# Two chained MoE-style layers in split float32: more float32 out-products, ten last steps on GpSimd, new engine orders, no spare matmuls

**Profiler page.** One profiled execution on the slowest core, in us unless ns is written; L12 is line 12 of the kernel. 1 busy time (PEld: TensorE's weight loads), 2 busy tenths in 40 slices (PEclk: granted clock), 3 DMA queues, 4 the chain that ended last, 5 costly groups with the idle time before them and its releaser, 6 DMA issues. The chain is left out here.

```text
span 1201.9 us, 17842 instructions
## 1 busy us (share of the span) xinstructions
PE 1186.5 (99%) x5145; PEld 963.2 (80%) x5145; DVE 1160.7 (97%) x1784; ACT 1065.5 (89%) x1980; POOL 1072.9 (89%) x829
## 2 busy tenths in 40 slices
PE   8999999999999999999999999999999999999998
PEld 6778888888888888888888888888888888888754
DVE  7999999999999999999999999999999999998898
ACT  7888899898998988989998899889999899888886
POOL 5989989898998989999898998999989899898874
PEclk9999999999999999999999999999999999999999
DMA  4400000000000000010000000000000000000010
GB/s 147 152 2 10 1 23 1 23 10 23 1 1 24 9 23 1 1 32 1 22 1 15 17 2 23 1 23 10 1 23 1 23 1 1 14 1 14 1 44 13
DMA packets 11313, 22.02 MB, mean 18 GB/s; under 512 B 1744, under 2 KB 3152, under 8 KB 11216
## 3 DMA queue, kind: packets, MB, share of 16 engines
q1 hardware_dynamic: 10928, 20.89, 5.9%
q10 hardware_dynamic: 288, 0.01, 0.0%
HBM read 14.60 MB, written 6.29 MB: 17 GB/s over the span
## 5 line engine op out<-in xcount | busy, mean ns | idle before, releaser
L525 POOL TENSOR_TENSOR den<-den,sqr 128x512 f32<-128x512 f32 x246 | 360.7, 1466 | 92.3 <-ACT den L499 91.1
L599 POOL TENSOR_TENSOR g_lo<-g,g_hi 128x512 fp32r<-128x512 f32 x246 | 319.4, 1298 | 7.9 <-ACT g_hi L605 7.9
L492 POOL TENSOR_TENSOR g_lo<-r,g_hi 128x512 fp32r<-128x512 f32 x235 | 309.9, 1319 | 1.7 <-ACT g_hi L605 1.3
L605 ACT ACTIVATE g_hi<-g 128x512 fp32r<-128x512 f32 x246 | 155.9, 634 | 54.9 <-PE y1b_acc L385 47.1
L529 ACT ACTIVATE rsq<-den 128x512 f32<-128x512 f32 x246 | 155.0, 630 | 45.6 <-POOL den L525 42.7
L519 DVE SCALAR_TENSOR_TENSOR num<-h,monic,num 128x512 f32<-128x512 f32 x246 | 184.6, 751 | 8.2
L513 DVE SCALAR_TENSOR_TENSOR num<-h,monic,sqr 128x512 f32<-128x512 f32 x246 | 183.2, 745 | 0.0
L552 DVE SCALAR_TENSOR_TENSOR h<-num,monic,h 128x512 f32<-128x512 f32 x238 | 178.3, 749 | 0.2
L478 DVE SCALAR_TENSOR_TENSOR r<-r,h 128x512 f32<-128x512 f32 x235 | 160.4, 683 | 14.2 <-ACT r L471 13.4
L545 DVE SCALAR_TENSOR_TENSOR den<-den,h 128x512 f32<-128x512 f32 x238 | 161.9, 680 | 1.0 <-ACT h L541 0.9
L574 DVE SCALAR_TENSOR_TENSOR g<-den,h 128x512 f32<-128x512 f32 x238 | 161.1, 677 | 0.2
(11 more groups left out here) (182 smaller groups left out, 2886.8 us busy)
## 6 DMA issues: line engine op xcount, KB each, us to landing
stage_w<-w_pack SPq DMA_DIRECT2D x16, 448.0 KB, 3.4
raw_a<-x_a SPq DMA_DIRECT2D x16, 259.0 KB, 3.2
out<-y_a SPq DMA_DIRECT2D x16, 256.0 KB, 2.0
out<-y_b SPq DMA_DIRECT2D x16, 128.0 KB, 2.3
raw_b<-x_b SPq DMA_DIRECT2D x14, 129.5 KB, 2.7
r<-w_pack SPq DMA_DIRECT2D x4, 96.0 KB, 2.0
raw_b<-x_b SPq DMA_DIRECT2D x4, 65.5 KB, 4.6
y_a<-w_pack SPq DMA_DIRECT2D x2, 96.0 KB, 2.3
```

The lines of the kernel that those rows point to most:

```text
L492: eng.tensor_tensor(g1_lo[t % 2][:, :], gated(t)[:, :], f32(g1_hi[t % 2][:, :]), ALU.subtract).then_inc(S["g1lo"], 1)
L525: eng.tensor_tensor(den_of(t), den_of(t), sqr_of(t), ALU.add).then_inc(S["den_sum"], 1)
L599: eng.tensor_tensor(g2_lo[t % 2][:, :], g2[t % 2][:, :], f32(g2_hi[t % 2][:, :]), ALU.subtract).then_inc(S["g2lo"], 1)
L605: return eng.activation(dst, src, ACT.Copy)
```

**Starting point.**

- measured time, median of 3: 1201.98 us
- profiled execution, its own time: 1204.0 us
- its span: 1201.9 us
- TensorE busy: 1186.5 us (99%)
- VectorE busy: 1160.7 us (97%)
- ScalarE busy: 1065.5 us (89%)
- GpSimd busy: 1072.9 us (89%)
- TensorE busy from 200 to 1100 us: 900.00 of 900.00 us
- TensorE busy from 20 to 60 us, and from 60 to 130 us: 37.45 of 40, 68.84 of 70 us
- TensorE busy from 1170 to 1185 us, and from 1185 to 1195 us: 14.79 of 15, 9.48 of 10 us

**Computes.**

```python
# x: 2 x 4096 x 192, weight: 8 heads x 7 taps; two layers, each d_model 192, d_ff 2048
w = softmax(weight)                                   # per head
x = causal_conv(x, w)                                 # 7 taps, per head, -> 8192 x 192
# layer 1
h = x @ w_in;  g = h * clip(h + 3, 0, 6) / 6;  x = g @ w_out
# layer 2
h = x @ w_in2
P = a[0] + a[1]*h + a[2]*h**2 + a[3]*h**3
Q = 1 + abs(b[0])*abs(h) + abs(b[1])*h**2
out = (P / (Q + 1e-6)) @ w_out2
```

**Change tried.** The float32 tiles go from nine to eleven and the last steps on GpSimd from four to ten. Six of the float32 weight tiles now land in the unused columns of the weight staging buffers, and their load is issued one block earlier. The spare matmuls between the last out-products are gone, and all 24 warming matmuls are of full size. The orders and lags of most stages change (those of START, TURN and END are shown; RAMP and MIDDLE have swaps of the same kind, RAMP ends at 28 and not 30, END begins at 259 and not 258). The small operations on the coefficients of P move from START to BEGIN, and c0 and c1 are made by one operation. In two functions the order of the waits changes.

```diff
 START = {
-    "vector": [("monic_side", 5), ("monic_safe", 6), ("monic_inverse", 7), ("monic_c2", 8), ("gate1", 0), ("monic_ratio", 9),
-             ("monic_c01", 10), ("monic_scale", 11), ("conv_b1", AHEAD, (2, 2, 2, 3, 5, 6, 7), 1), ("g1lo", 1),
-             ("conv_a", AHEAD, (0, 3, 5, 7, 8, 10))],
+    "vector": [("gate1", 0), ("conv_b1", AHEAD, (2, 2, 2, 3, 5, 6, 7), 1), ("g1lo", 1),
+             ("conv_a", AHEAD, (2, 3, 5, 7, 8, 10))],
...
 END = {
-    "vector": [("num2", 1), ("g_neg", 2), ("num1", 1), ("x2b_lo", SUM1, 8), ("newton", 1), ("g_first", 1),
-             ("x2b_res", SUM1, 3), ("g2lo", 2), ("y2b_sum", SUM2, -2)],
-    "gpsimd": [("den_sum", 0), ("g2lo", 2), ("x2a_lo", SUM1, 4), ("g_neg", 2)],
+    "vector": [("g_neg", 2), ("num2", 0), ("x2b_lo", SUM1, 9), ("num1", 1), ("newton", 1), ("g_first", 1),
+             ("x2b_res", SUM1, 2), ("g2lo", 2), ("y2b_sum", SUM2, -2)],
+    "gpsimd": [("den_sum", 0), ("x2a_lo", SUM1, 4), ("g2lo", 2), ("g_neg", 2)],
...
 TURN = {
-    "tensor": [("out2", 6), ("in2", 1)],
+    "tensor": [("out2", 5), ("in2", 0)],
...
-START_END, RAMP_END, END_AT = 12, 30, 258
+START_END, RAMP_END, END_AT = 12, 28, 259
...
-FULL = (2, 3, 5, 6, 8, 9, 11, 12, 14)
-LAST_STEP_GPSIMD = (3, 6, 9, 12)
-KEEP = {4: 3, 3: 3, 2: 2}
+FULL = (2, 3, 5, 6, 7, 9, 10, 11, 12, 13, 14)
+LAST_STEP_GPSIMD = (2, 3, 5, 6, 7, 9, 10, 11, 12, 13)
+KEEP = {}
...
-        spent = [r1[0], r1[1], y_a[0], raw_a[1], x2b_rest]
-        w_full = {t: spent[i // 2][:, i % 2 * (DA + DB):(i % 2 + 1) * (DA + DB)] for i, t in enumerate(full)}
+        D = DA + DB
+        spent = [st[:, BLK:BLK + 2 * D] for st in stage_w] + [r1[0], r1[1], y_a[0], raw_a[1], x2b_rest]
+        w_full = {t: spent[i // 2][:, i % 2 * D:(i % 2 + 1) * D] for i, t in enumerate(full)}
+        in_stage = full[:2 * W_STAGES]
...
             if t in full:
-                eng.wait_ge(d_w_full, 16 * len(full))
                 wait_g(eng, t)
+                if t in in_stage:
+                    eng.wait_ge(d_w_stage, 16 * len(in_stage))
+                else:
+                    eng.wait_ge(d_w_full, 16 * (len(full) - len(in_stage)))
...
         def g_neg(eng, t):
             if (t in on_gpsimd) != (eng is nc.gpsimd):
                 return
-            eng.wait_ge(S["newton"], t + 1)
-            eng.wait_ge(S["g_first"], t + 1)
+            if eng is nc.gpsimd:
+                eng.wait_ge(S["less_two"], gpsimds(t))
             if t - 2 in full:
                 eng.wait_ge(S["n2_done"], t - 1)
             else:
                 after(eng, S["g2lo"], splits(t - 2))
+            eng.wait_ge(S["newton"], t + 1)
+            eng.wait_ge(S["g_first"], t + 1)
             if eng is nc.gpsimd:
-                eng.wait_ge(S["less_two"], gpsimds(t))
...
         def store_y(eng, k):
+            if k == NB - 3:
+                load_w_full(eng, in_stage, d_w_stage, ("w_in_done", 2 * n_chunks), ("w_out_done", 2 * n_chunks))
             if k == NB - 2:
-                load_w_full(eng)
+                load_w_full(eng, full[len(in_stage):], d_w_full, ("g1lo", NT), ("x2a_lo", NB),
+                            ("conv_a_tap", K * NB), ("x2b_lo", NB))
...
-            for i in range(WARM):
-                rows, cols = P if i < WARM - 9 or i >= WARM - 6 else DB, BLK if i < WARM - 6 else HALF
-                eng.matmul(h1_of(H_BANKS - 1)[0:rows, 0:cols], ones[:, 0:rows], ones[:, 0:cols],
-                           start=True, stop=True)
+            for _ in range(WARM):
+                eng.matmul(h1_of(H_BANKS - 1), ones[:, 0:P], ones[:, :], start=True, stop=True)
```

More of the change, by code:

```diff
@@ L22 @@
 SUMS_READY, TAPS_READY = 5, 4
-MONIC_READY = 8
+MONIC_READY = 7
 TINY = 1e-18
@@ L47 @@
     "scalar": [("relu1", -1), ("root_step", 8), ("w_out_hi", 2), ("root_square", 7), ("root_first", 6),
-             ("root_end", 8), ("g1hi", 1), ("registers", 8), ("w_in_hi", 2), ("root_guess", 5), ("root_begin", 4),
-             ("root_rest", 7), ("conv_a_first", AHEAD, -4)],
-    "vector": [("monic_side", 5), ("monic_safe", 6), ("monic_inverse", 7), ("monic_c2", 8), ("gate1", 0), ("monic_ratio", 9),
-             ("monic_c01", 10), ("monic_scale", 11), ("conv_b1", AHEAD, (2, 2, 2, 3, 5, 6, 7), 1), ("g1lo", 1),
-             ("conv_a", AHEAD, (0, 3, 5, 7, 8, 10))],
+             ("root_end", 8), ("registers", 8), ("g1hi", 1), ("w_in_hi", 2), ("root_guess", 5),
+             ("root_begin", 4), ("conv_a_first", AHEAD, -4), ("root_rest", 7)],
+    "vector": [("gate1", 0), ("conv_b1", AHEAD, (2, 2, 2, 3, 5, 6, 7), 1), ("g1lo", 1),
+             ("conv_a", AHEAD, (2, 3, 5, 7, 8, 10))],
     "gpsimd": [("w_in_lo", 2), ("w_out_lo", 1)],
@@ L57 @@
     "tensor": [("in1", 0), ("out1", 3)],
-    "scalar": [("y1a_out", SUM1, 1), ("cs_b_hi", AHEAD, -4, 1), ("relu1", 0), ("w_in_hi", 2),
-             ("conv_b_first", PAIR_AHEAD, 14, 0), ("w_out_hi", 1), ("registers", 17), ("x2b_hi", SUM1, 0),
-             ("root_end", -1), ("x2a_hi", SUM1, 1), ("g1hi", 1), ("cs_a_hi", AHEAD, 6)],
+    "scalar": [("y1a_out", SUM1, 1), ("cs_b_hi", AHEAD, -4, 1), ("relu1", 0), ("w_in_hi", 2), ("w_out_hi", 1),
+             ("conv_b_first", PAIR_AHEAD, 14, 0), ("registers", 17), ("x2b_hi", SUM1, 0), ("root_end", -1),
+             ("x2a_hi", SUM1, 1), ("g1hi", 1), ("cs_a_hi", AHEAD, 6)],
     "vector": [("cs_b_lo", AHEAD, -12, 1), ("conv_b_head", PAIR_AHEAD, (14, 17, 17), 0), ("gate1", 0),
-             ("x2b_res", SUM1, 0), ("g1lo", 1), ("x2b_lo", SUM1, 0), ("conv_a", AHEAD, (6, 4, 4, 16, 4, 5))],
-    "gpsimd": [("cs_a_lo", AHEAD, 6), ("w_in_lo", 2), ("w_out_lo", 1)],
+             ("monic_c01", 17), ("x2b_res", SUM1, 0), ("x2b_lo", SUM1, 0),
+             ("conv_a", AHEAD, (6, 4, 4, 16, 4, 5)), ("g1lo", 1), ("monic_side", 12), ("monic_safe", 13),
+             ("monic_inverse", 14), ("monic_c2", 15), ("monic_ratio", 16), ("monic_scale", 17)],
+    "gpsimd": [("w_in_lo", 2), ("cs_a_lo", AHEAD, 6), ("w_out_lo", 0)],
 }
@@ L68 @@
     "scalar": [("conv_a_first", AHEAD, -1), ("w_in_hi", -4), ("relu1", 0), ("rec2", 1), ("sq2", 0), ("abs2", 0),
-             ("g2hi", 2), ("g1hi", 0), ("rsq2", 0), ("w_out_hi", -2), ("cs_a_hi", AHEAD, 7)],
+             ("g2hi", 2), ("w_out_hi", -2), ("g1hi", 0), ("cs_a_hi", AHEAD, 9), ("rsq2", 0)],
     "vector": [("num2", 1), ("conv_a", AHEAD, (-1, 4, 4, 5, 7, 8)), ("conv_b_tail", AHEAD, (9, 11, 13), 0),
-             ("g1lo", 2), ("num1", 1), ("g_neg", 2), ("gate1", 0), ("newton", 1), ("g_first", 1)],
-    "gpsimd": [("x2a_lo", SUM1, 2), ("den_sum", 0), ("w_in_lo", -10), ("w_out_lo", 7), ("g1lo", 0),
+             ("g1lo", 2), ("num1", 1), ("gate1", 0), ("g_neg", 2), ("newton", 1), ("g_first", 1)],
+    "gpsimd": [("w_out_lo", 6), ("x2a_lo", SUM1, 2), ("den_sum", 0), ("w_in_lo", -10), ("g1lo", 0),
              ("cs_a_lo", AHEAD, 13), ("g2lo", 2)],
@@ L78 @@
     "scalar": [("y2b_move", SUM2, 0), ("y2a_out", SUM2, 0), ("cs_b_hi", AHEAD, 13, 0),
[L79 to L85, removed]
+             ("conv_a_first", AHEAD, -1), ("cs_a_hi", AHEAD, 10), ("rsq2", 1), ("y1a_out", SUM1, 0),
+             ("x2a_hi", SUM1, 0), ("relu1", 0), ("rec2", 1), ("conv_b_first", PAIR_AHEAD, 11, 0), ("sq2", 0),
+             ("abs2", 0), ("cs_b_hi", AHEAD, 5, 1), ("g1hi", 0), ("x2b_hi", SUM1, -1), ("g2hi", 2)],
+    "vector": [("num2", 1), ("x2b_res", SUM1, 0), ("num1", 1), ("x2b_lo", SUM1, 0), ("cs_b_lo", AHEAD, 15, 0),
+             ("y2b_sum", SUM2, 0), ("g_neg", 2), ("gate1", 0), ("newton", 1),
+             ("conv_a", AHEAD + 1, (1, 4, 5, 6, 7, 8)), ("cs_b_lo", AHEAD, 10, 1),
              ("conv_b_head", PAIR_AHEAD, (11, 13, 14), 0), ("conv_b_tail", AHEAD, (10, 11, 12), 0),
@@ L92 @@
     "tensor": [("in2", 1), ("out2", 5)],
-    "scalar": [("y2a_out", SUM2, -1), ("sq2", 0), ("rsq2", 1), ("y1a_out", SUM1, -3), ("abs2", 0),
-             ("x2b_hi", SUM1, -2), ("rec2", 1), ("less_two", 2), ("g2hi", 2), ("x2a_hi", SUM1, -3),
+    "scalar": [("x2a_hi", SUM1, -3), ("y1a_out", SUM1, -3), ("sq2", 0), ("abs2", 0), ("y2a_out", SUM2, -1),
+             ("rsq2", 1), ("less_two", 2), ("x2b_hi", SUM1, -2), ("rec2", 1), ("g2hi", 2),
              ("y2b_move", SUM2, -3)],
-    "vector": [("num2", 1), ("g_neg", 2), ("num1", 1), ("x2b_lo", SUM1, 8), ("newton", 1), ("g_first", 1),
-             ("x2b_res", SUM1, 3), ("g2lo", 2), ("y2b_sum", SUM2, -2)],
-    "gpsimd": [("den_sum", 0), ("g2lo", 2), ("x2a_lo", SUM1, 4), ("g_neg", 2)],
+    "vector": [("g_neg", 2), ("num2", 0), ("x2b_lo", SUM1, 9), ("num1", 1), ("newton", 1), ("g_first", 1),
+             ("x2b_res", SUM1, 2), ("g2lo", 2), ("y2b_sum", SUM2, -2)],
+    "gpsimd": [("den_sum", 0), ("x2a_lo", SUM1, 4), ("g2lo", 2), ("g_neg", 2)],
 }
@@ L101 @@
     "sync": [("store_y", SUM2, 1)],
-    "tensor": [("out2", 6), ("in2", 1)],
-    "scalar": [("less_two", 2), ("y1a_out", SUM1, 0), ("rsq2", 1), ("x2a_hi", SUM1, 0), ("abs2", 0),
-             ("x2b_hi", SUM1, -10), ("sq2", 0), ("rec2", 1), ("y2a_out", SUM2, 2), ("g2hi", 2),
+    "tensor": [("out2", 5), ("in2", 0)],
```

(48 more changed lines are left out.)

**After the run.** The edit cost 0.80% of the run time.

The changed kernel takes 1211.75 us (median; four runs from 1211.65 to 1211.83) against 1202.00 us, a ratio of 1.0080 with a 95% interval of 1.0063 to 1.0098: slower by 9.75 us. The forecast was 1199.2 us.

What follows compares the result with a forecast made beforehand. TensorE, without a gap, bounds the steady stretch; VectorE's passes set the pace in the tail until TensorE becomes the limit. 1202.0 - 2.0 (tail) - 0.7 (start) - 0.1 (coefficients) = 1199.2 us, range 1196.8 to 1202.3 us.

Steps and rivals of the forecast that it cites:

- the new orders of the middle can gain nothing there and lose only if one starves it: Steady middle: TensorE has no gap (900.00 of 900.00 us), so new orders cannot gain there; no term in the sum.
- The named way to the other side: Tail: without spare matmuls and with ten late GpSimd results, TensorE waits 0.5 us more at half the tiles, clock falls: 1204.5 us.
- The tail's gain: End of the kernel: six last steps move from VectorE to GpSimd, winning 2.0 us of TensorE's idle time.
- The start's gain of 0.7 us: Start: six full-size warming matmuls fill some 0.6 us of the 1.10 us gap; perhaps 0.7 us with a clock staying up.
- the coefficient operations: Small operations that leave a busy VectorE at 26 to 40 us, claimed to gain 0.1 us.

**Why the prediction was wrong.**

**The main cause.** The forecast was 1199.2 us, a gain of 2.8 us; the kernel took 1211.75 us, 9.75 us more than before. One edit in the middle stage's list of VectorE, which moves six taps of the 128-row convolution one tile later, makes VectorE lose a race against GpSimd by 0.04 us once in every two blocks. The loser waits for most of what is left of the other's operation. VectorE's low part of the 64-row convolution output, two inputs in SBUF, then takes 1.80 us and not 0.69 us (308.13 us, against a GpSimd sum that began at 308.09 us). VectorE comes to the next gate late, layer 1's PSUM bank is freed late, and TensorE's weight loads stand still 1.13 us there, and some 0.4 us more four tiles later, where VectorE has another long operation (1.66 us) that the kernel before had too and had slack for. The pattern of two blocks takes 146.43 us where it took 145.06 us (179.41 to 324.47 us in the kernel before); over seven of them that is about 9.6 us, of the 9.75 us measured. Three runs show it. The kernel before with this edit alone took 1211.93 us, as much as the whole change (1211.75). The changed kernel with all its orders kept, and only a wait added to GpSimd's sum in those seven tiles so that VectorE goes first, took 1204.05 us; with the same wait one tile too late it took 1211.85 us. The changed kernel with only the taps back at their old tile took 1204.55 us. ScalarE's new order has no part in it: with ScalarE's split of the 128-row convolution back at its old place the kernel took 1211.81 us.

The Trainium skill, page "SBUF — State Buffer", section "Who interferes with whom", names such a thing: a VectorE instruction with two SBUF inputs contends with a GpSimd instruction that reads SBUF, and "Issue order, not op shape, decides who blocks." The rows agree in both directions: behind a tap that began at 303.46 us GpSimd's sum took 1.83 us and not 1.30; behind a sum VectorE's operation took 1.80 us and not 0.69. VectorE's operations that take one input from PSUM (h) stayed at 0.68 to 0.76 us beside the same GpSimd work.

**The step that failed: "the new orders of the middle can gain nothing there and lose only if one starves it".** The sentence is true, but the loss that it names got no term in the sum. It was the largest one: from 200 to 1100 us alone TensorE is full (900.00 of 900 us), so what it loses there is never won back, and VectorE is 98% busy (880.47 us), so it has little slack to catch up. The diff moved taps by a tile and swapped operations in VectorE's and ScalarE's lists there, and the prediction names no row of the middle's operations. The kernel before held the warning: a conv_b tap of 1.66 us (at 324.47, 0.19 us behind a GpSimd pass) beside others of 0.75, and GpSimd sums of 1.77 us beside 1.30. In these rows the length depends on who began first, so a new order can turn it. With the middle's old order in the changed kernel 9.4 us came back (1202.34 us).

**The second gap, some 2 us of the loss.** The wait that made VectorE go first took away the 1.13 us gaps and left a gap of 0.37 us in every two blocks; the pattern then took 145.36 us and not 145.06. Seven times 0.30 us is 2.1 us, and that kernel's 1204.05 us lies 1.7 us above the 1202.34 us of the run with the middle's whole old order. Which part of the new order keeps this gap open is not shown. The run with the taps alone put back (1204.55 us) does not have this gap but another one, 0.29 us in each block: TensorE's first matmul on layer 1's 64-row sum waits for the second half of its split, because another VectorE pass of 0.75 us now stands between the halves. That pass's new place was not run alone, and neither the changed kernel nor the one with the wait shows that gap.

**The named way to the other side was the wrong one.** It put the risk (1204.5 us) on the tail: late GpSimd results and a falling clock without the spare matmuls. With the old middle and the new tail the kernel took 1202.34 us, as before, and the granted clock was 1.00 in the tail's windows up to 1195 us. The tail's wait for GpSimd's last step exists, 0.8 us before the last float32 tile, but it is one wait and not five, and the kernel before had as much of it in two waits (0.30 and 0.52 us).

**The tail's gain: right mechanism, size off.** Moving six last steps from VectorE to GpSimd was to win 2.0 us of TensorE's idle time there. In the run with the old middle the stretch from the last block's begin in layer 2 to the end shrank from 61.0 to 59.8 us: 1.2 us. TensorE's wait for ScalarE's copy of the sum between two blocks grew from 0.45 to 1.54 us, which is enough to account for the rest.

**The start's gain of 0.7 us was there at 21 us, though not by filling the gap, and was lost again by 56 us.** The prediction took it from the gap of 1.10 us before the first real matmul. In the profiled execution of the kernel before, TensorE stood idle 1.10 and 0.61 us after its warming matmuls, and its next matmuls were 0.43 us apart instead of 0.23 us, which is the 1.2 GHz level (granted clock 0.57 from 12 to 16 us). That cost about 2 us, but the median time does not hold it: this execution took 1204.0 us, the median was 1202.0, and the prediction did not set the two side by side. In a trace of the same start with the clock at 1.00 (the kernel before with the taps shifted) the warming took 7.91 us and left no gap. With all warming matmuls of full size it took 8.16 and 8.61 us in two profiled executions, and the first real matmul came later, at 10.43 and 10.87 us instead of 10.19. Even so the changed kernel with the old middle was 0.63 us ahead at 21 us, and 0.89 us behind at 56 us; on the way it waits 0.55 us for GpSimd's low part of a weight (win_lo) and 0.95 us, not 0.61, for ScalarE's copy of a sum. So between 21 and 56 us, where each engine's orders are new too, it lost 1.5 us. This is read from one trace of each; no run changed these stages alone. It fits the times: everything outside the middle together came to 1202.34 against 1202.11 us, the tail's 1.2 us included.

**What stays open.** No run isolates the start, nor the coefficient operations moved out of it (priced at 0.1 us), nor the orders between 21 and 56 us that lost 1.5 us. In the middle, the 0.4 us gap that the wait leaves open has no run of its own.

**What to carry to other kernels.**

In a stage where one engine is full and a second nearly so, price every reordering by what one slip costs times how often the stage repeats it, before looking at the part that the change is about: here 1.37 us in every 145 us came to about 9.6 us. Look for operations of one shape that appear in two lengths; here they marked pairs of VectorE and GpSimd work whose outcome a shift of 0.12 us turned, and where the wrong one won, a semaphore wait that fixed who goes first gave back 7.7 us. And compare the profiled execution's own time with the median before reading a gain off one of its rows.

**What the runs showed of the hardware that was not expected.**

- The race is sharp and repeats. With VectorE 0.08 us ahead its operation took 0.69 us and GpSimd's 1.77 us; with VectorE 0.04 us behind, 1.80 us and 1.30 us, seven times out of seven in each of the four kernels whose traces have the long operation.
- It is dearer for one side: GpSimd's sum lost 0.5 us behind VectorE (1.77 to 1.83 for 1.30), VectorE lost 1.1 us behind GpSimd (1.80 for 0.69). Each loses most of what was left of the other's operation: 0.47 of 0.61 us, 1.11 of 1.26 us, and for the 1.66 us tap 0.91 of 1.11 us.
- Adding a wait made a kernel 7.7 us faster (1211.75 to 1204.05 us).
- The clock in the first 20 us differs between executions of one start: it was 0.91 there in the profiled execution of the kernel before, and 1.00 in that of the same start with the taps shifted. In the first TensorE had stood idle 1.10 and 0.61 us after the warming matmuls, in the second 0.59 us once. Of 31 runs of the kernel before, five were 1.5 to 4.5 us above the median, with a mean clock of 0.997 to 0.999 where all others had 1.000. Full-size warming did not end such runs: of 30 runs of three kernels that have it, four were 1.2 to 1.5 us above their medians.
